# Column side of the weighted sums by head, and x products once a pair of heads

**Profiler page.** How to read it: one execution, slowest core, us unless ns; L and a number is a source line. 1 busy time by engine, 2 the same in 40 slices (tenths; PEclk the granted TensorE clock), 3 DMA queues, 4 the chain that set the end, 5 groups by cost and what they waited for, 6 DMA issues and landing times.

```text
span 753.2 us, 19354 instructions
## 1 busy us (share of the span) xinstructions
PE 732.1 (97%) x7785; PEld 633.8 (84%) x7793; DVE 467.8 (62%) x1088; ACT 262.1 (35%) x546; POOL 155.4 (21%) x192
## 2 busy tenths in 40 slices
PE   8899999999998999999999999999999999999996
PEld 5688888888876599999999999888887888788885
DVE  4788888888899989779679523633234333343331
ACT  4777787777852121221222123210122101311011
POOL 4634655565550101101101110000002000100002
PEclk9999999999999999999999999999999999999999
DMA  7275465556430355436336477200001000000001
GB/s 149 54 168 133 115 161 134 136 132 153 122 94 3 116 201 203 141 125 234 129 131 221 154 269 263 74 1 0 1 1 56 0 0 0 28 28 0 0 0 56
DMA packets 59106, 75.07 MB, mean 100 GB/s; under 512 B 28752, under 2 KB 43088, under 8 KB 58160
## 3 DMA queue, kind: packets, MB, share of 16 engines
q1 hardware_dynamic: 56560, 67.15, 30.3%
q0 software_dynamic: 2208, 7.21, 2.9%
q10 hardware_dynamic: 288, 0.01, 0.0%
HBM read 64.92 MB, written 6.29 MB: 95 GB/s over the span
## 4 chain that ended last, share of the span: by engine, by line
PE 91%; DVE 4%; issue 2%; ACT 2%; POOL 1%; DVEq 0%; POOLq 0%; ACTq 0%
PE quad_ps L1549 17%; PE quad_ps L1449 11%; PE quad_ps L1437 11%; PE quad_ps L1265 9%; PE score_ps L1532 8%; PE quad_ps L1532 8%; PE side_ps L1374 3%; PE quad_ps L1206 3%; PE quad_ps L1234 3%; PE score_ps L1248 2%; PE side_ps L1248 2%; PE score_ps L1249 2%; PE side_ps L1249 2%; PE quad_ps L1274 1%; PE quad_ps L1212 1%
## 5 line engine op out<-in xcount | busy, mean ns | idle before, releaser
L1549 PE MATMUL quad_ps<-y_s,w_in_s 128*128 128x512 f32 x576 | 137.9, 390 | 2.7 <-DVE y_s L1155 2.0
L1549 PEld LDWEIGHTS quad_ps<-y_s,w_in_s 128*128 128x128 f32 x576 | 108.0, 188 | 26.1 <-DVE y_s L1155 2.8
L1173 DVE TENSOR_TENSOR gate<-quad_ps,sig 128x512 f32<-128x512 f32 x48 | 33.2, 692 | 145.9 <-ACT sig L653 145.9
L529 ACT ACTIVATE att_area<-att_area 128x768 f32<-128x768 f32 x96 | 90.1, 939 | 47.9 <-DVE att_area L866 47.5
L653 ACT ACTIVATE sig<-quad_ps 128x512 f32<-128x512 f32 x48 | 28.7, 598 | 210.5 <-PE quad_ps L1549 210.5
L1437 PE MATMUL quad_ps<-area,experts_w 128*128 128x192 f32 x512 | 96.1, 335 | 1.9 <-ACT area L613 1.6
L1449 PE MATMUL quad_ps<-area,experts_w 128*128 128x192 f32 x512 | 87.2, 328 | 0.0
L1437 PEld LDWEIGHTS quad_ps<-area,experts_w 128*128 128x128 f32 x512 | 81.8, 190 | 2.7 <-ACT area L613 2.7
L1449 PEld LDWEIGHTS quad_ps<-area,experts_w 128*128 128x128 f32 x512 | 82.9, 190 | 0.0
L1532 PE MATMUL score_ps<-w_out_s,gate_s 128*128 128x512 f32 x288 | 72.6, 390 | 0.0
L1532 PE MATMUL quad_ps<-w_out_s,gate_s 128*128 128x512 f32 x288 | 72.6, 389 | 0.0
(11 more groups left out here) (180 smaller groups left out, 1153.6 us busy)
## 6 DMA issues: line engine op xcount, KB each, us to landing
experts_w<-in_moe_w SPq DMA_DIRECT2D x15, 2048.0 KB, 8.5
att_area<-in_v SPq DMA_DIRECT2D x64, 192.0 KB, 3.7
experts_w<-in_moe_w_in SPq DMA_DIRECT2D x8, 512.0 KB, 5.5
w_out_raw<-in_moe_w_out SPq DMA_DIRECT2D x4, 1024.0 KB, 7.9
experts_w<-in_k SPq DMA_DIRECT2D x16, 192.0 KB, 3.3
experts_w<-in_q SPq DMA_DIRECT2D x16, 192.0 KB, 3.5
k_bits<-k_parts SPq DMA_DIRECT2D x16, 192.0 KB, 3.4
x_rows<-att_area SPq DMA_DIRECT2D x8, 384.0 KB, 2.9
```

Of the source, the lines that this page charges most:

```text
L529: nc.scalar.activation(probs[c % 3], probs[c % 3], ACT.Exp, scale=-1.0, bias=neg_max[:, c:c + 1], accum_out=row_sum[:, c:c + 1]).then_inc( ...
L1173: nc.vector.tensor_tensor(gate[:, :], layer_ps[f % 2][:, 0:GT], sig[:, :], ALU.mult).then_inc(s_mul, 1)
L1549: done = nc.tensor.matmul(layer_ps[f % 2][:, 0:GT], w_in_s[:, a, w_cols], y_s[:, c, b, :], start=(c == 0 and a + b == 0), stop=(c == DC - ...
```

**Old kernel.**

- time, median of 3 runs: 756.09 us (754.25 to 757.13)
- profiled execution: 754.96 us, span 753.2 us
- TensorE busy: 732.1 us (97%)
- TensorE weight loads: 633.8 us (84%)
- VectorE busy: 467.8 us (62%)
- ScalarE busy: 262.1 us (35%)
- GpSimd busy: 155.4 us (21%)
- chain that ended last: TensorE 91%, VectorE 4%, issue 2%, ScalarE 2%, GpSimd 1%

**Computes.**

```python
# q, k, v: (2, 8, 768, 64) f32, proj: (64, 6)
scores = scale * np.matmul(q, k.transpose(0, 1, 3, 2))
scores = np.where(mask, scores, -1000000000.0)      # mask: equal 6-bit buckets of q and k
scores = scores - np.max(scores, axis=-1, keepdims=True)
attn = np.exp(scores)
attn = attn / (np.sum(attn, axis=-1, keepdims=True) + 1e-09)
attn_out = np.matmul(attn, v)
x = np.ascontiguousarray(attn_out.transpose(0, 2, 1, 3)).reshape(B * S, H * D)   # (1536, 512)
logits = x @ w_gate                                 # (512, 8); capacity routing follows,
...                                                 # then the experts' two layers and the gated layer
```

**Patch.**

- Weighted sums: all key blocks of a pair's first head write rows 0-63 of the sums, all of its second head rows 64-127. ScalarE copies only the 64 rows of the head.
- `to_x` becomes block diagonal with 144 columns: 128 of identity and 8 of `w_gate` for each head of the pair. `x_rows` runs once a pair, into a place across two banks (`x_ps`), and the scaling of x and of the logits is one instruction each a pair; GpSimd still adds the logits of each head.
- The bits fills of a head stand in two parts, two fills each, after score tile issues t = 4 and t = 5, and use other banks than before. ScalarE's drains move accordingly.
- x is drained only in the first head of a pair, and the writes of x wait for one drain a pair.

```diff
-    DE = D + E
+    PE2 = P + 2 * E
...
+        X_BANK = 512 - T // 2 * PE2
+        x_ps = quad_ps[:, X_BANK:X_BANK + T * PE2].rearrange("p (t e) -> p t e", e=PE2)
...
-        def prep_bank(h, i):
+        def prep_bank(h, i, p):
 
             if isinstance(h, int) and h == 0:
                 return quads[i % 4]
-            return quads[i if i < 4 else 1 + (i - 4) % 3]
+            if i < 4 or p == 1:
+                return quads[i % 4]
+            return quads[2 + i % 2]
...
-            def turned(h):
+            def turned(h, p):
 
                 act.wait_ge(s_pv, h + 1)
-                nc.scalar.activation(weighted_t.rearrange("p (t a j) -> p a t j", t=T, j=Q), sums_ps, ACT.Copy).then_inc(s_turned, 1)
+                side = slice(D * p, D * (p + 1))
+                nc.scalar.activation(weighted_t[side].rearrange("p (t a j) -> p a t j", t=T, j=Q), sums_ps[side], ACT.Copy).then_inc(s_turned, 1)
...
                         if t == 2 and not (first and p == 0):
-                            if not first:
-                                act.wait_ge(s_x_full, h - 1)
-                            turned(h - 1)
-                        if t in (3, 4) and not last:
-                            for i in range(4 * (t - 3), 4 * (t - 2)):
+                            if not first and p == 1:
+                                act.wait_ge(s_x_full, g)
+                            turned(h - 1, 1 - p)
+                        if t == 3 and not last:
+                            for i in range(4):
                                 drain_work(h + 2, i, p)
...
+            def logits_of_pair():
+
+                nc.vector.tensor_tensor(by_head(head_logits, E), by_head(x_ps[:, :, P:PE2], E), inv_of(E),
+                                        ALU.mult).then_inc(s_head_logits, 1)
+
+            def x_of_pair():
+
+                nc.vector.tensor_tensor(by_head(x_nat, D), by_head(x_ps[:, :, 0:P], D), inv_of(D), ALU.mult).then_inc(s_x_free, 1)
...
-                        if t == T - 1 and not (first and p == 0):
-                            if p == 1:
-                                dve.wait_ge(s_xw, 16 * g + 16)
-                            dve.wait_ge(s_logits, h)
+                        if t == T - 1 and p == 0 and not first:
+                            dve.wait_ge(s_xw, 16 * g)
+                            dve.wait_ge(s_logits, 2 * g - 1)
                             dve.wait_ge(s_norm_step, 2 * h)
-                            drain_x(h - 1, 1 - p, work_ps if last and p else quads[0])
+                            dve.wait_ge(s_x_full, g)
+                            logits_of_pair()
+                            x_of_pair()
...
-            def bits_of_head(h, p):
-
-                for i in range(4, PREP):
-                    fill_work(h, i, p, PREP * h + i - 2)
-
-            def x_rows(h, bank, free=None):
-
-                rhs = to_x[:, h % H, :] if isinstance(h, int) else to_x[:, bass.ds(h % H, 1), :].rearrange("p a e -> p (a e)")
+            def bits_of_head(h, p, first):
+
+                for i in range(first, first + 2):
+                    fill_work(h, i, p, PREP * h + (i - 1 if p == 0 else i - 3))
+
+            def x_rows(g, free=None):
+
+                rhs = to_x[:, g % PPB, :] if isinstance(g, int) else to_x[:, bass.ds(g % PPB, 1), :].rearrange("p a e -> p (a e)")
                 if free is not None:
                     pe.wait_ge(s_work_free, free)
-                pe.wait_ge(s_turned, h + 1)
+                pe.wait_ge(s_turned, 2 * g + 2)
                 for t in range(T):
-                    last = nc.tensor.matmul(bank[:, t * DE:(t + 1) * DE], weighted_t[:, t * P:(t + 1) * P], rhs, start=True, stop=True)
+                    last = nc.tensor.matmul(x_ps[:, t, :], weighted_t[:, t * P:(t + 1) * P], rhs, start=True, stop=True)
                 last.then_inc(s_x_full, 1)
...
+                side = slice(D * p, D * (p + 1))
                 for b in range(b0, b0 + n):
                     for a in range(P // Q):
                         rows = slice(Q * a, Q * (a + 1))
-                        side = slice(D * (b % 2), D * (b % 2 + 1))
                         done = nc.tensor.matmul(quad_ps[side, 512 * a:512 * a + QT],
                                                 v_quarters[p][rows, b % 4, D * (b // 4):D * (b // 4 + 1)],
-                                                probs_t[p][rows, :, Q * b:Q * (b + 1)], start=(b < 2), stop=(b >= KB - 2))
+                                                probs_t[p][rows, :, Q * b:Q * (b + 1)], start=(b == 0), stop=(b == KB - 1))
...
-                            if not last:
-                                bits_of_head(h + 2, p)
+                        if t in (4, 5) and not last:
+                            bits_of_head(h + 2, p, 2 * t - 4)
+                        if t == 4 and p == 0 and not begin:
+                            x_rows(g - 1, None if last else PREP * (h + 2) + 2)
```

More of the change, by code:

```diff
@@ L186, in routed_layers @@
         x_nat = att(T, P)
-        head_logits = att(T, E)
+        head_logits = att(T, 2 * E)
         neg_max = att(2 * T)
@@ L190, in routed_layers @@
         row_inv = att(2 * T)
-        bit_proj = att(P)
-        to_x = att(H, DE)
+        to_x = att(PPB, PE2)
         v_quarters = [att(P // Q, T * D) for _ in range(2)]
@@ L195, in routed_layers @@
         weighted_t = att(S)
+        bit_proj = weighted_t[:, 0:P]
         probs_t = [att(T, S), expert_w(4 * T * P, 0, T * S).rearrange("p (t n) -> p t n", t=T)]
@@ L406, in _ @@
             load_v(1, 1)
-            for r0 in (0, D):
-                sp.dma_start(to_x[r0:r0 + D, :, D:DE], w_gate.rearrange("(h d) e -> d h e", d=D)).then_inc(s_wg, 16)
+            for p in range(2):
+                gates = w_gate.rearrange("(m p d) e -> p d m e", p=2, d=D)[p]
+                sp.dma_start(to_x[D * p:D * (p + 1), :, P + E * p:P + E * (p + 1)], gates).then_inc(s_wg, 16)
             cross(1, k_drained(1))
@@ L421, in pair @@
                 if write:
-                    sp.wait_ge(s_x_free, 2 * g + 1)
+                    sp.wait_ge(s_x_free, g + 1)
                     sp.dma_start(x_out(g - 1), x_nat).then_inc(s_xw, 16)
@@ L513, in drain_work @@
             def drain_work(h, i, p):
-                kind, half, bank = PREP_KINDS[i], i % 2, prep_bank(h, i)
+                kind, half, bank = PREP_KINDS[i], i % 2, prep_bank(h, i, p)
                 cols = slice(half * HALF, (half + 1) * HALF)
@@ L559, in pair @@
                         c = p * T + t
+                        if t in (4, 5) and not last:
+                            for i in range(2 * (t - 4), 2 * (t - 3)):
+                                drain_work(h + 2, 4 + i, p)
                         next_exp(2 * T * g + c, c, last)
@@ L585, in _ @@
             nc.scalar.activation(one_hot[:, :, CAP:2 * P], none, ACT.Copy).then_inc(s_cleared, 1)
-            act.wait_ge(s_x_full, HEADS - 1)
-            turned(HEADS - 1)
+            turned(HEADS - 1, 1)
             def second_batch_row_out():
@@ L695, in more_constants @@
                 step(nc.gpsimd.memset(pending[:, :], 1.0))
-                for r0 in (0, D):
-                    rows = slice(r0, r0 + D)
-                    step(nc.gpsimd.tensor_copy(to_x[rows, :, 0:D], ident[rows, rows].unsqueeze(1).broadcast_to([D, H, D])))
+                for p in range(2):
+                    rows, others = slice(D * p, D * (p + 1)), slice(D * (1 - p), D * (2 - p))
+                    step(nc.gpsimd.tensor_copy(to_x[rows, :, rows], ident[rows, rows].unsqueeze(1).broadcast_to([D, PPB, D])))
+                    step(nc.gpsimd.memset(to_x[rows, :, others], 0.0))
+                    step(nc.gpsimd.memset(to_x[rows, :, P + E * (1 - p):P + E * (2 - p)], 0.0))
                 step(nc.gpsimd.memset(assigned[:, :, :], 0.0))
@@ L749, in finish_bits, with add_logits @@
                 hold(s_bits, h + 1)
[L751 to L758, removed]
+            def add_logits(g):
+                pool.wait_ge(s_head_logits, g + 1)
+                b = g // PPB
+                part = logits[:, b * T:(b + 1) * T, :] if isinstance(g, int) else logits[:, bass.ds(b * T, T), :]
+                pool.wait_ge(s_logits, 2 * g + 1)
+                for p in range(2):
+                    nc.gpsimd.tensor_tensor(part, part, head_logits[:, :, E * p:E * (p + 1)], ALU.add).then_inc(s_logits, 1)
+                    hold(s_logits, 2 * g + 2 + p)
             def split_w_in(g):
@@ L787, in pair @@
                         finish_bits(h + 2, p, k_drained(h + 2) + 2)
-                    if not (first and p == 0) and not (last and p == 1):
-                        add_logits(h - 1)
+                    if p == 0 and not first:
+                        add_logits(g - 1)
             def split_beside(g, h):
@@ L836, in first_bits, with by_head, inv_of @@
                                             ALU.is_lt, ALU.add).then_inc(s_work_free, 1)
[L838 to L859, removed]
+            def by_head(a, n):
```

(41 more changed lines are left out.)

**Estimate beforehand.** The prediction took TensorE to bound the attention loop. It summed 756 us before, +61 us for the weighted sums and -9 us for x products and fills to 808 us, range 782 to 822, slower given 0.91.

**After the run.** Slower: a run takes 8.8% more time than it did.

The changed kernel takes 821.73 us (median of 4 runs, 820.5 to 822.61) against 755.57 us: ratio 1.0877, 95% interval 1.0858 to 1.0897, or +66.2 us. The kernel before has one run more here than in the table ahead of the change, so its median moved from 756.09.

A forecast was written before the change was run, and what follows sets the result against it.

The forecast's parts named there:

- TensorE bounds the attention, so what it gains or loses there moves the end: Attention loop: TensorE busy all 13.34 us a head, VectorE 11.48 us, so TensorE's gains or losses move the end.
- Eight blocks of 32 x 64 in flight before, four after: Weighted sums: one column side a head halves the blocks in flight, adding 1.7 to 2.1 us a half, +54 to +68 us.
- The other way out, records issued at 22 ns whatever their side: Weighted sums: issuing sets the pace, a half stays 2.14 us, only savings show, about 748 us; faster given 0.06.
- the lower bound of 3.8 us a half: Weighted sums after the change: about 3.8 us a half instead of 4.3 if issuing partly holds the present pace.
- x products save 6 us: x products once a pair with 144 columns: about 1.9 us instead of 2.7, so 8 x 0.8 = 6 us saved.
- The moved fills remove about 3 us of gaps: Bits fills split in two: removes at most their small gaps on TensorE, 0.1 to 0.25 us a head, about 3 us.
- The main term: Weighted sums on one column side in the attention loop: the loss, put into the sum as +61 us.
- the two small terms: Savings on TensorE from x products (6 us) and split bits fills (about 3 us), together -9 us.
- The forecast's largest terms: Whole kernel: 756 us before, upper end of the weighted sums' loss +68 us, savings of 9 us.

**Why the prediction was right, and where its sum was off.**

The main cause of the measured outcome is the column side of the weighted sums. In the kernel before, with nothing changed but that all key blocks of a head write the same 64 rows, the time goes from 754.35 to 816.75 us, +62.4 us; the whole change makes +66.2 us. With the side put back to alternate inside the changed kernel, the time is 759.63 us. The traces show the matmuls of the weighted sums (records, 96 in each of the two halves of a head's sums) starting in sets, one right after the other within a set. The sets start 163 ns apart whatever the side does: sets of eight records where both sides are used, of four where one is.

- **TensorE bounds the attention, so what it gains or loses there moves the end: right.** It was busy for all of a head's 13.34 us, and the loss in the weighted sums (61.2 us in the trace) arrived at the end in full, to about 1 us (+62.4 us with the side alone changed).
- **Eight blocks of 32 x 64 in flight before, four after: right.** I had read it from two paces: 22.3 ns a record in the weighted sums against 188 ns for a whole-array record of as many columns. The 188 ns were too long, being read from a group with other work between its records (back to back such records start 163 ns apart), and the 22.3 ns include the start and the end of a half; what the argument needs is that a set of eight takes what one whole-array record takes, and it does, 163 ns each. The half went from 2.14 to 4.06 us, 24 such periods and 0.16 us. I had said 3.8 to 4.3 us, and +54 to +68 us in all. The Trainium skill, page TensorEngine Tiling (Array Packing), section Tiling Modes, lists the 32 x 64 split as eight tiles and says that different tiles can load weights and multiply in parallel; the trace agrees, with eight records in 163 ns on both sides and four in 163 ns on one. Adding into two alternating PSUM places on the same side changed nothing (4.06 us a half, 821.06 us), so the side is occupied, not the place; whether the array's columns or the PSUM rows behind them, no run separates.
- **The other way out, records issued at 22 ns whatever their side: wrong.** With 96 columns instead of 192 on one side the half took 2.14 us, at 192 it takes 4.06: the streamed data set the pace. The trace of the kernel before already spoke against it, since within a set its records start about 7 ns apart. For the same reason the lower bound of 3.8 us a half, for a present pace partly held by issuing, had no ground.
- **x products save 6 us: mis-sized.** The interpolation between a 72-column and a 192-column record gave about 1.9 us for a product with 144 columns; it took 1.38 us, hardly more than the 1.36 us of one with 72. So the products shrank by 10.7 us. One end of the line was the 188 ns that were too long; the other, the 72-column record, is not at the pace of its columns (see the last section).
- **The moved fills remove about 3 us of gaps: wrong even in its sign, and this is the step that failed.** I had counted TensorE's work and not its waits. All waits up to the first expert grew by 15.2 us. The second head of a pair has no x product now, and in it TensorE finds the q bits not yet drained by ScalarE when it reaches the weighted sums: 1.24 us of waiting in the middle of the loop, 8.9 us in all. When ScalarE drains them ahead of the exponential that stood before them, the wait is gone and the kernel takes 813.1 us, about 9 us less by the ratios to the kernel before. Putting the fills and the drains back where they stood took off only 2.5 us of the wait. So it is mostly not the split. In the kernel before, the q bits were drained 0.60 us ahead of the weighted sums, less than the 1.36 us of the product, so the product had been covering the drains; this is argued from the traces, as no run put the product alone back. In the first head of a pair the k bits now go to the third and fourth bank, whose last contents are the q copies, and the fill waits 0.69 us for them, 4.1 us in all; this I read from the trace and did not try by itself. Another 2.0 us is one wait of the scores for GpSimd's q bits.
- **The sum:** 61.2 (weighted sums) - 10.7 (x products) + 15.2 (waits) = 65.7 us, beside 65.6 us between the profiled spans and 66.2 us between the medians. I had +61 - 6 - 3 = +52. The main term was right; the two small terms were together some 14 us too good. With the side put back, everything else in the change is worth +4.6 us (ratio 1.0061): its saving was given back as waits. There waits grew by 12.8 us (21.1 against 8.3) and products shrank by 10.7, +2.1 us; the first expert starts 3.3 us later, and another 1.5 us came in the experts' layers, whose matmuls the change does not touch. Neither the 1.2 us between the first two nor the 1.5 us has a traced cause.
- **That the time fell inside the range is luck in part.** The forecast's largest terms reach only 756 + 68 - 9 = 815 us. That 821.73 us lies within 782 to 822, by 0.3 us, is owed to the margin above the sum and not to a term in it; the waits that fill the difference were not foreseen.

**What to carry to other kernels.**

Here a matmul with 32 contraction rows and 64 output rows left room for others beside it, and what counted was over how many different blocks the neighbouring matmuls were spread. Before the place of an output in PSUM is changed, write down the pair (row group, output side) of consecutive matmuls: here the same 96 records cost 2.14 us over eight pairs and 4.06 us over four. (That the two sides must alternate in the program's order was not tried: no run used both sides one after the other.) And work taken off the bounding engine may have been what hid another engine's latency: ask what ends last at the next wait when the bounding engine arrives there earlier (here 1.36 us was taken away in the second head of a pair, and 1.24 us of new wait stood there). And before a cost is read from a group's busy time divided by its count, look whether the records follow each other back to back: 188 ns by the group with other work in between, 163 ns from start to start.

**What the runs showed that I had not expected.**

- Record starts of the x products are 112 ns apart with 72 columns and 122 to 123 ns with 144; the experts' records with 192 columns are 163 ns apart, and sets of four with 96 columns 83 ns. From 163 ns for 192 columns an estimate by columns gives 122 ns for 144 and 82 for 96, as measured, but 61 ns for 72. So the product with 72 columns was held by something other than its columns, which no run here names, and twice the columns cost a tenth more time. (Twelve records 122.5 ns apart are 1.47 us; from start to next group it is 1.38, as the next scores start 27 ns after the last record, against about 80 ns before. The union of the products' busy time fell from 24.6 to 13.2 us, by 11.4 where the starts give 10.7.) A line from 72 to 192 columns overestimates what lies in between.
- Four blocks with 96 columns and eight blocks with 192 columns ran at the same 2.14 us for 96 records, 22.3 ns each, which looks like a floor for issuing or loading. The starts do not bear that out: within a set records start about 7 ns apart, and the sets of eight wait out the same 163 ns as a single whole-array record, while the sets of four with 96 columns wait out 83 ns. The equal 2.14 us comes of half the columns in twice as many sets (24 x 83 ns against 12 x 163 ns). A floor below some 20 ns a record would not show in these runs.
